# Matrix products in split precision: rounded factor first, rest last, and the low-rank Z in three column slices

## The diff under test

In `down`, in the first products `up` and in `channels`, the three products per block are put in another order: first, for all three contraction or output blocks, the two that read the rounded part of the activation, then the three that read its rest. The waits are divided in the same way: a wait for the rounded part (from ScalarE) stands ahead of the first six products, the wait for the rest (from VectorE) ahead of the last three. `theta` and the token mixing keep their order. Z is rounded and split in three slices of 128 columns, in the order high 0, high 1, rest 0, high 2, rest 1, rest 2, and each of the three products with V waits for its slice alone. On VectorE the three `u_rest` now come ahead of the `square_sum` of the next batch.

```diff
--- before.py
+++ after.py
@@ -235,7 +235,8 @@
         s_y = sem("s_y", C)
         s_x = sem("s_x", C)
         s_rank = sem("s_rank", 1)
-        s_z3 = sem("s_z3", 2)
+        s_z3_hi = sem("s_z3_hi", KD)
+        s_z3 = sem("s_z3", KD)
         s_u = sem("s_u", 2 * KD)
         s_u_hi = sem("s_u_hi", 2 * KD)
         s_u_sb = sem("s_u_sb", 2 * KD)
@@ -968,15 +969,16 @@
                     if c + 1 < C:
                         next_state(b, c)
 
-                dve.wait_ge(s_rank.sem, s_rank.at(b, 1))
-                d.tensor_copy(Z3[:, :], bank[4][0:3 * R, 0:D]).then_inc(s_z3.sem, 1)
-                dve.wait_ge(s_z3.sem, s_z3.at(b, 1))
-                d.tensor_tensor(Z3[R:2 * R, :], bank[4][R:2 * R, 0:D], Z3[R:2 * R, :].bitcast(F32), ALU.subtract)\
-                    .then_inc(s_z3.sem, 1)
+                z3_high(b, 0)
+                z3_high(b, 1)
+                z3_rest(b, 0)
+                z3_high(b, 2)
+                z3_rest(b, 1)
+                z3_rest(b, 2)
+                for n in range(KD):
+                    u_rest(b, n)
                 if not last:
                     square_sum(b_next, 0)
-                for n in range(KD):
-                    u_rest(b, n)
                 for n in range(2 * F):
                     if n == F:
                         add_u(b, 0)
@@ -1037,6 +1039,19 @@
                 d.tensor_tensor(V3[2 * R:3 * R, :], V3_raw[2 * R:3 * R, :], V3[2 * R:3 * R, :].bitcast(F32), ALU.subtract)\
                     .then_inc(s_v3.sem, 1)
 
+            def z3_high(b, kd):
+
+                dve.wait_ge(s_rank.sem, s_rank.at(b, 1))
+                cols = slice(kd * P, (kd + 1) * P)
+                d.tensor_copy(Z3[:, cols], bank[4][0:3 * R, cols]).then_inc(s_z3_hi.sem, 1)
+
+            def z3_rest(b, kd):
+
+                dve.wait_ge(s_z3_hi.sem, s_z3_hi.at(b, kd + 1))
+                cols = slice(kd * P, (kd + 1) * P)
+                d.tensor_tensor(Z3[R:2 * R, cols], bank[4][R:2 * R, cols], Z3[R:2 * R, cols].bitcast(F32), ALU.subtract)\
+                    .then_inc(s_z3.sem, 1)
+
             def u_rest(b, n):
 
                 kd = n % KD
@@ -1263,23 +1278,32 @@
                     pe.wait_ge(s_hid_sb.sem, s_hid_sb.at(b, n - 2))
                 for kd in range(KD):
                     if f == 0:
+                        pe.wait_ge(s_u_hi.sem, s_u_hi.at(b, half * KD + kd + 1))
+                    for i in range(2):
+                        mm(hidden_bank[n % 3][:, 0:N2], w1_sb[:, i, kd, f * P:(f + 1) * P], uT[:, 0, kd, :],
+                           start=kd + i == 0, stop=False)
+                for kd in range(KD):
+                    if f == 0:
                         pe.wait_ge(s_u_sb.sem, s_u_sb.at(b, half * KD + kd + 1))
-                    for i, j in PARTS:
-                        ins = mm(hidden_bank[n % 3][:, 0:N2], w1_sb[:, i, kd, f * P:(f + 1) * P], uT[:, j, kd, :],
-                                 start=kd + i + j == 0, stop=kd == KD - 1 and i == 1)
+                    ins = mm(hidden_bank[n % 3][:, 0:N2], w1_sb[:, 0, kd, f * P:(f + 1) * P], uT[:, 1, kd, :],
+                             start=False, stop=kd == KD - 1)
                 ins.then_inc(s_hid.sem, 1)
 
             def down(b, n):
                 half, f = n // F, n % F
                 if b == 0 and half == 0:
                     pe.wait_ge(s_split.sem, PIECES + f // 2 + 1)
+                pe.wait_ge(s_hid_hi.sem, s_hid_hi.at(b, n + 1))
+                for m in range(KD):
+                    if f == 0 and half == 1:
+                        pe.wait_ge(s_x2.sem, s_x2.at(b, m + 1))
+                    for i in range(2):
+                        mm(bank[2 + m][:, 0:N2], w2_sb[:, i, f, m * P:(m + 1) * P], hT[:, n % 3, 0, :],
+                           start=f + i == 0, stop=False)
                 pe.wait_ge(s_hid_sb.sem, s_hid_sb.at(b, n + 1))
-                if f == 0 and half == 1:
-                    pe.wait_ge(s_x2.sem, s_x2.at(b, KD))
                 for m in range(KD):
-                    for i, j in PARTS:
-                        ins = mm(bank[2 + m][:, 0:N2], w2_sb[:, i, f, m * P:(m + 1) * P], hT[:, n % 3, j, :],
-                                 start=f + i + j == 0, stop=f == F - 1 and i == 1)
+                    ins = mm(bank[2 + m][:, 0:N2], w2_sb[:, 0, f, m * P:(m + 1) * P], hT[:, n % 3, 1, :],
+                             start=False, stop=f == F - 1)
                 ins.then_inc(s_down.sem, 1)
 
             def theta(b, s, last):
@@ -1345,12 +1369,19 @@
             def channels(b, n):
 
                 half, m = n // KD, n % KD
+                if n == KD:
+                    pe.wait_ge(s_x3.sem, s_x3.at(b, 2 * KD))
+                for kd in range(KD):
+                    if m == 0:
+                        pe.wait_ge(s_x3_hi.sem, s_x3_hi.at(b, half * KD + kd + 1))
+                    for i in range(2):
+                        mm(channel_bank[n][:, 0:N2], tc_sb[:, i, KD + kd, m * P:(m + 1) * P], xs[half][:, 0, kd, :],
+                           start=kd + i == 0, stop=False)
                 for kd in range(KD):
                     if m == 0:
                         pe.wait_ge(s_x3_lo.sem, s_x3_lo.at(b, half * KD + kd + 1))
-                    for i, j in PARTS:
-                        ins = mm(channel_bank[n][:, 0:N2], tc_sb[:, i, KD + kd, m * P:(m + 1) * P],
-                                 xs[half][:, j, kd, :], start=kd + i + j == 0, stop=kd == KD - 1 and i == 1)
+                    ins = mm(channel_bank[n][:, 0:N2], tc_sb[:, 0, KD + kd, m * P:(m + 1) * P], xs[half][:, 1, kd, :],
+                             start=False, stop=kd == KD - 1)
                 ins.then_inc(s_ch.sem, 1)
 
             def batch(b, last):
@@ -1363,10 +1394,10 @@
                 outputs(b, C - 1)
                 u_rows(b, 0)
                 rank(b, C - 1)
-                pe.wait_ge(s_z3.sem, s_z3.at(b, 2))
                 if b == 0:
                     pe.wait_ge(s_v3.sem, 2)
                 for n in range(KD):
+                    pe.wait_ge(s_z3.sem, s_z3.at(b, n + 1))
                     u_mixed(b, n)
                 up(b, 0)
                 up(b, 1)
```

## The computation

```python
def _attn_ref(q, k, v, a_re, a_im):                 # B, H, S, D = 4, 8, 768, 48
    mag = np.sqrt(a_re * a_re + a_im * a_im)
    scale = np.minimum(mag, 0.999) / (mag + 1e-06)
    a_re_n, a_im_n = (a_re * scale, a_im * scale)
...
    for t in range(S):
        ar, ai = (a_re_n[:, :, t, :, None], a_im_n[:, :, t, :, None])
        new_re = ar * S_re - ai * S_im
        new_im = ar * S_im + ai * S_re
        kv = np.einsum('bhd,bhe->bhde', k[:, :, t], v[:, :, t])
        S_re, S_im = (new_re + kv, new_im)
        y[:, :, t] = np.einsum('bhd,bhde->bhe', q[:, :, t], S_re)

def _moe_ref(x, U, V, w_ch1, w_ch2):                # x 4 x 768 x 384, rank 32, hidden 1536
    xt = x.transpose(0, 2, 1)
    h = xt @ U @ V
    u = x + h.transpose(0, 2, 1)
    ch = np.maximum(u @ w_ch1, 0.0) @ w_ch2
    return (u + ch).astype(np.float32)

def _moe2_ref(x, w_theta, w_tok_r, w_tok_i, w_ch):
    theta = x @ w_theta
    cos_t, sin_t = (np.cos(theta), np.sin(theta))
    zr = x * cos_t
    zi = x * sin_t
    yr = np.einsum('ts,bsd->btd', w_tok_r, zr)
    yi = np.einsum('ts,bsd->btd', w_tok_i, zi)
    y = yr + yi
    u = x + y
    return (u + np.maximum(u @ w_ch, 0.0)).astype(np.float32)
```

## Baseline

| | |
|---|---|
| median time of 3 runs | 825.09 us (824.9 to 826.15) |
| time of the profiled execution | 822.3 us |
| span of the profiled execution | 820.6 us |
| mean granted TensorE clock | 0.99 of full speed |
| TensorE matmul busy | 713.8 us, 87% |
| TensorE weight load busy | 684.3 us, 83% |
| VectorE busy | 497.6 us, 61% |
| ScalarE busy | 381.9 us, 46% |
| GpSimd busy | 174.5 us, 21% |

### One profiled run, no edit

How to read it: one execution, slowest core, us unless ns; L and a number is a source line. 1 busy time by engine, 2 the same in 40 slices (tenths; PEclk the granted TensorE clock), 3 DMA queues, 4 the chain that set the end, 5 groups by cost and what they waited for, 6 DMA issues and landing times.

```text
span 820.6 us, 13068 instructions
## 1 busy us (share of the span) xinstructions
PE 713.8 (87%) x4944; PEld 684.3 (83%) x4944; DVE 497.6 (61%) x896; ACT 381.9 (47%) x875; POOL 174.5 (21%) x169
## 2 busy tenths in 40 slices
PE   0005989788999998999999998999999998999998
PEld 0005879778999888989999888999999888999998
DVE  6986937656746765757747756756747742222544
ACT  5854847736423445845423545845423542222321
POOL 7230656473200014230100024130100001020100
PEclk9999999899999999999999999999999999999999
DMA  9506545536566771022165860021165833000351
GB/s 318 181 0 173 149 133 171 166 105 216 191 234 189 213 208 43 1 78 78 37 233 174 228 196 20 1 98 59 52 219 173 240 99 144 1 1 1 116 193 58
DMA packets 52718, 106.49 MB, mean 130 GB/s; under 512 B 9552, under 2 KB 33360, under 8 KB 52656
## 3 DMA queue, kind: packets, MB, share of 16 engines
q1 hardware_dynamic: 52656, 105.66, 40.7%
HBM read 72.55 MB, written 14.16 MB: 106 GB/s over the span
## 4 chain that ended last, share of the span: by engine, by line
PE 68%; DVE 15%; ACT 8%; issue 4%; DMA 3%; SPq 1%; POOL 0%; ACTq 0%; DVEq 0%
PE bank L1146 65%; DVE logr L859 2%; DMA stream<-in_w_tok 1%; ACT scale L637 1%; DVE phasor L905 1%; DVE hT L1050 1%; DVE phasor L896 1%; DVE phasor L909 1%; DVE phasor L903 1%; DVE stream L915 1%; ACT hT L691 1%; PE bank L1307 1%; PE bank L1156 1%; DVE logr L855 1%; PE bank L1186 1%
## 5 line engine op out<-in xcount | busy, mean ns | idle before, releaser
L1146 PE MATMUL bank<-hT,w_sb 128*128 128x384 f32 x864 | 168.1, 341 | 9.5 <-DVE hT L1050 9.5
L1146 PE MATMUL bank<-uT,w_sb 128*128 128x384 f32 x864 | 167.3, 341 | 3.4 <-DVE uT L1044 3.4
L1146 PEld LDWEIGHTS bank<-hT,w_sb 128*128 128x128 f32 x864 | 152.0, 190 | 14.2 <-DVE hT L1050 14.0
L1146 PE MATMUL bank<-tok,z 128*128 128x384 f32 x864 | 157.7, 337 | 0.0
L1146 PEld LDWEIGHTS bank<-uT,w_sb 128*128 128x128 f32 x864 | 153.6, 192 | 4.6 <-DVE uT L1044 3.4
L1146 PEld LDWEIGHTS bank<-tok,z 128*128 128x128 f32 x864 | 149.5, 188 | 0.0
L1050 DVE SCALAR_TENSOR_TENSOR hT<-bank,hT 128x384 fp32r<-128x384 f32 x96 | 53.0, 554 | 78.7 <-ACT hT L691 78.7
L691 ACT ACTIVATE hT<-bank 128x384 fp32r<-128x384 f32 x96 | 46.1, 480 | 81.3 <-PE bank L1146 81.2
L1156 PE MATMUL bank<-ident,stream 128*128 128x128 f32 x72 | 10.5, 285 | 65.4 <-DVE stream L926 65.4
L1156 PEld LDWEIGHTS bank<-ident,stream 128*128 128x128 f32 x72 | 8.7, 147 | 65.5 <-issue 65.4
L545 POOL TENSOR_TENSOR xs<-x_sb,xs 128x384 fp32r<-128x384 f32 x24 | 27.2, 1146 | 140.9 <-ACT xs L708 140.9
(11 more groups left out here) (136 smaller groups left out, 1221.3 us busy)
## 6 DMA issues: line engine op xcount, KB each, us to landing
tok<-w_tok_split SPq DMA_DIRECT2D x48, 768.0 KB, 4.5
stream<-in_qk SPq DMA_DIRECT2D x24, 384.0 KB, 3.9
w_tok_split<-tok_part SPq DMA_DIRECT2D x24, 384.0 KB, 3.0
stream<-in_a SPq DMA_DIRECT2D x19, 384.0 KB, 4.6
w_raw<-in_w SPq DMA_DIRECT2D x12, 384.0 KB, 7.0
stream<-in_w_tok SPq DMA_DIRECT2D x24, 192.0 KB, 3.0
region<-stream SPq DMA_DIRECT2D x16, 256.0 KB, 3.5
region<-qk SPq DMA_DIRECT2D x16, 256.0 KB, 3.5
```

Source lines behind the costliest of these rows:

```text
L1146: return t.matmul(o, lhsT, rhs, start=start, stop=stop, is_transpose=turned)
```

## Measured

The kernel now needs 1.0% less time.

| | before | after |
|---|---|---|
| median time, runs | 825.0 us, 4 | 816.65 us, 4 (815.35 to 817.02) |
| ratio | | 0.9896, 95% interval 0.9878 to 0.9914 |
| profiled execution: time, span | 822.3, 820.6 us | 816.28, 814.6 us |
| TensorE matmul / VectorE busy in the span | 713.8 / 497.6 us | 711.9 / 505.6 us |

The change makes the kernel 8.35 us faster by the medians; the forecast was 5 us. Repeated, it gave 817.61 us against 823.96 us: 6.4 us by the medians, 7.6 us by the ratio (0.9908, 0.9885 to 0.9931). The two profiled spans differ by 6.0 us only.

A forecast was written before the change was run, and what follows sets the result against it. TensorE was taken as the bound in up, down and mixing. Gains of 0.8 + 3.4 + 1.8 = 6.0 us, less about 1 us coming back, gave 5 us less: 820.1 us, range 816.8 to 823.2.

The forecast's parts named there:

- the end of the sum: After adding the gains: about 1 us of the 6.0 us returns as waits on VectorE's preparation of the next batch.
- the edges of the forecast: Clock falls at the entrance: going away, another 3 us won; in all four batches instead of two, 827 us.
- Products down: Waits on hT, 9.5 us: the 3.4 us outside batch 0 go almost whole, plus 0.8 us in batch 0.
- The entrance: From Z to the first products up: 0.6 us won per batch, 1.8 us for the three not paced otherwise.
- the 0.8 us of batch 0: Waits on hT in batch 0: the 0.23 us wait and a quarter (0.6 us) of the 2.32 us one won.
- The clock: Granted clock fell after the idle entrance: 27 first products up took 6.51 us, for about 4.95 at full clock.
- the strongest way to the slower side: Thinner entrance brings the clock fall in all four batches, preparation eats most of the gain: 827 us; chance of slower 0.05.

The follow-up runs named there:

- 816.13 us for down: Kernel before with products down in the new order and the entrance filled with overwritten products (6 and 4): 816.13 us against 823.61 us, ratio 0.9915.
- 816.18 us for both: Kernel before with up, down and channels in the new order, Z in one piece, entrance filled (6 and 1): 816.18 us against 823.61 us, ratio 0.9916.

## Looking back

### Why the prediction was right in direction and too small in size

The kernel went from 825.0 to 816.65 us. The main cause is that products down start on the rounded half of the hidden block and no longer stand for VectorE: with that part alone the kernel ran 4.4 us faster (819.99 against 823.96 us, ratio 0.9946), and with the same order but the old wait not at all (824.4 against 824.14 us). The second cause is the first product up, which starts on the rounded half of u: alone it gave 3.0 us. Z in slices alone gave nothing that the runs can show (823.8 against 824.14 us), the last channel products alone neither (824.99 us). The two parts add up to 7.4 us; in the same round the whole change gave 7.6 us by the ratio, 6.4 by the medians.

The step that failed is the end of the sum: of the 6.0 us counted for down and the entrances, "about 1 us comes back as waits on VectorE's preparation of the next batch". Outside batch 0 nothing came back. And the falls of TensorE's granted clock were left out of the sum and put at the edges of the forecast, though each costs 1.2 to 1.6 us and the kernel before has two to four of them per execution. Point by point:

- Products down: the forecast counted the 3.4 us of waits outside batch 0, plus 0.8 us inside it, 4.2 us in all. Measured 4.4 us alone. Right in sum, but made of other pieces. Outside batch 0 the stretches from the second half of a batch to the last product with U of the next gave 2.07 + 1.16 + 0.74 = 4.0 us in the profiled pair. The seven waits there became two of 0.27 and 0.28 us, and still the gain is larger than 3.4 us, because a wait costs more than its row says. In the trace of the kernel before a wait of 0.48 us stands between a group that starts at 542.33 us and one at 546.21; two undisturbed groups take 2 x 1.56 = 3.12 us, so 3.88 - 3.12 = 0.76 us were lost:

```profile
542.33 1.73 PE L1146 MATMUL bank<-uT,w_sb 128*128 128x384 f32 x9
544.54 1.83 PE L1146 MATMUL bank<-hT,w_sb 128*128 128x384 f32 x9 [0.48 <-DVE hT L1050]
546.21 1.72 PE L1146 MATMUL bank<-uT,w_sb 128*128 128x384 f32 x9
```

  The idle time is counted from the modelled end of the last matmul (341 ns long in the rows, while matmuls follow each other every 1.56 / 9 = 0.173 us), so 0.17 us of overlap that an unbroken stream would have had is lost on top; the other 0.11 us is the group behind the wait, which takes 1.67 us to the next start instead of 1.56. The same step also shows that the six products ahead of the rest take 6 x 0.173 = 1.0 us, not the 1.2 us counted; still more than any wait outside batch 0. The Trainium skill, TensorE: Matmul & The Clock Gate, section "Single matmul latency", gives (398 + N) / 2.4 ns for one bf16 matmul at the full clock, an estimate of 326 ns at 384 columns; the rows' 341 ns for these fp32 products are near it, but their ends are modelled and measure nothing of their own.

- The entrance: the forecast was 0.6 us per batch for batches 1 to 3, 1.8 us. In the traces at the full clock, from the last product with U to the product with V of the second half, it is 36.24 us instead of 36.85, so 0.61 us. Right; 0.47 us of it are up, 0.14 us the slices. What up won beyond that, 3.0 us instead of 4 x 0.47 = 1.9, goes with a higher granted clock (0.991 against 0.988).

- Waits that come back: in batches 1 to 3 the wait for the third bank of the second half is 1.02, 1.02 and 0.67 us before and after, and the waits on hT did not return. In batch 0 they came back whole: those on hT were 6.1 us and are 6.6 us, that on uT went from 5.1 to 6.7 us. So the deduction belonged to the 0.8 us of batch 0. In the profiled pair the whole batch won 0.42 us, but the same stretch takes 195.96 to 198.28 us in the profiles of kernels that start both products on the rest, against 196.59 and 197.17 us in the changed kernel, so no gain is shown there. That it is the splitting of the token weights that paces batch 0 is read from the chain of waits and was not tried.

- The clock: the fall was no rare event. It was seen in 17 of 24 entrances in six profiles of kernels that start up on the rest, in 7 of 20 of five profiles that start it on the rounded part, and in none of 24 where products whose results are overwritten filled the gap. In batches 1 to 3 that is 14 of 18 entrances against 6 of 15, so 2.3 falls per execution at 1.55 us against 1.2 at 1.22 us: an estimate of 3.6 - 1.5 = 2.1 us. The kernel before with its entrance filled ran 3.9 us faster (820.9 against 824.82 us), which agrees with 3.6 us. The timed executions allow less for the change: the mean granted clock of 81 executions of before is 0.9884, of ten of the changed kernel 0.9896, which is 2.0 us less time at the half clock, worth about 1 us of work (an estimate; these means also hold falls inside batch 0). The ten are not alike: the first four show 0.991 to 0.993 and 816.65 us, the six of the repeat 0.988 on average and 817.61 us.

So the waits removed explain some 5.8 us in the traces (4.0 + 1.8) and the clock another 1 to 2 us, together about what the timed runs gave, 6.4 to 8.4 us. They can't be added up more closely. With 2.1 us for the clock and the 0.4 us of batch 0 the sum would be 8.3 us, and that it meets 8.35 us is luck. The profiled pair shows only 6.0 us because the profiled execution of before had two falls at the entrances; another one had four. Its own time, 822.3 us beside a median of 825.09, had said so before the forecast: a profile that is 2.8 us quicker than the median hides something that the median has. For the same reason the strongest way to the slower side, "this fall in all four batches instead of two", had its price wrong: the kernel before has four falls already in some executions, and its median holds them.

How rare the falls become in the changed kernel is the open end; that they cost 3 to 4 us in the kernel before rests on timed runs. Whether down and up add fully at a steady clock stays open too (816.13 us for down, 816.18 us for both).

### What to carry to other kernels

Where an operand is made in two steps by two engines, let the consumer start with the products that need only the first step and put the wait for the second between them: the cost is a wait instruction, the gain is every short wait of the tensor engine, and each cost more than its row says (0.76 us for 0.48, 0.93 us for 0.66). Where the stage is paced by others, as batch 0 here, the waits only move. Cutting the producer into slices brought 0.1 to 0.2 us per batch, since a slice costs more than its share (0.28 us for a third of the columns against 0.55 us for all). Before forecasting from a single profile compare its own time with the median, and look at the granted clock after every thin stretch: a fall there belongs into the sum, with the share of executions that have it.

### What the runs showed of the hardware

The granted TensorE clock falls from full to 0.5 (2.4 to 1.2 GHz) after a stretch in which no single wait was longer than 1.23 us: in batch 2 of the kernel before TensorE had done small matmuls, waited 0.25, 1.23 and 0.82 us and done three products in between (5.02 us of matmul busy time from 490 to 497 us, still at the full clock). Two microseconds inside such a fall, batch 0 of the same execution:

```profile
120.00:122.00 2.00, 2.00 (x8) 2.00 (x7) 0.56 (x1) 1.33 (x4) 2.00 (x4) 0.50 0.01 4
```

The same program fell at two entrances in one execution and at four in another. A fall costs 1.55 us in the kernel before and 1.22 us in the changed one; why it costs less there was not tried. Further falls lie inside batch 0, where TensorE stands up to 5.1 us for the preparation; their price is not known. The Trainium skill, TensorE: Matmul & The Clock Gate, section "Why this matters for your kernels", advises against idle gaps between bursts of matmuls. The traces agree in kind, and show more: several short gaps with thin work between them were enough, in 17 of 24 entrances. Ten products of 384 columns whose results nobody reads kept the clock up at all four entrances of the profiled execution and made the kernel 3.9 us faster.
